# Two blocks of attention moved from a chunk's first product into its down product

**Trace summary.** How to read it: one execution, slowest core, us unless ns; L and a number is a source line. 1 busy time by engine, 2 the same in 40 slices (tenths; PEclk the granted TensorE clock), 3 DMA queues, 4 the chain that set the end, 5 groups by cost and what they waited for, 6 DMA issues and landing times.

```text
span 433.2 us, 10214 instructions
## 1 busy us (share of the span) xinstructions
PE 418.6 (97%) x3680; PEld 384.8 (89%) x3680; DVE 317.1 (73%) x1109; ACT 275.7 (64%) x885; POOL 86.6 (20%) x121
## 2 busy tenths in 40 slices
PE   7879999699999999999999999999999999999997
PEld 5557689698899989998889988998889999999997
DVE  5978969768966788288994788378894778457750
ACT  3867883957668754587767854487666954276132
POOL 2142659620002300050000500032000320023000
PEclk9999999979999999999999999999999999999999
DMA  8873220002112002300223002120211000000002
GB/s 296 313 264 92 73 76 2 0 2 73 42 53 75 2 6 72 127 2 2 76 64 101 2 3 74 58 71 2 75 50 67 2 2 2 28 29 2 0 17 94
DMA packets 24274, 25.84 MB, mean 60 GB/s; under 512 B 6048, under 2 KB 18336, under 8 KB 24224
## 3 DMA queue, kind: packets, MB, share of 16 engines
q1 hardware_dynamic: 23696, 24.93, 17.8%
q10 hardware_dynamic: 528, 0.26, 0.2%
HBM read 20.47 MB, written 4.72 MB: 58 GB/s over the span
## 4 chain that ended last, share of the span: by engine, by line
PE 78%; DVE 13%; ACT 5%; issue 2%; DMA 1%; DVEq 0%; ACTq 0%
PE bank L1019 20%; PE bank L1020 20%; PE bank L1021 20%; PE bank L993 6%; PE bank L946 5%; PE bank L962 5%; PE bank L1072 2%; DVE gate L864 2%; DVE conv L806 2%; ACT conv L593 1%; DVE wide_all L712 1%; DVE probs_all L712 1%; DVE wide_all L744 1%; ACT bank L584 1%; DMA k_all<-k_t 1%
## 5 line engine op out<-in xcount | busy, mean ns | idle before, releaser
L1019 PE MATMUL bank<-g_hi,w_hi 128*128 128x288 f32 x384 | 115.9, 302 | 0.0
L1020 PE MATMUL bank<-g_lo,w_hi 128*128 128x288 f32 x384 | 113.3, 295 | 0.0
L1021 PE MATMUL bank<-g_hi,w_lo 128*128 128x288 f32 x384 | 113.1, 295 | 0.0
L475 POOL TENSOR_TENSOR g_lo<-conv,g_hi 128x288 fp32r<-128x288 f32 x64 | 52.9, 828 | 287.6 <-ACT g_hi L606 287.5
L1019 PE MATMUL bank<-x_hi,w_hi 128*128 128x290 f32 (+1 forms) x352 | 105.2, 299 | 3.5 <-issue 3.5
L806 DVE SCALAR_TENSOR_TENSOR conv<-bank,taps,conv 128x288 f32<-128x288 f32 (+1 forms) x128 | 65.6, 514 | 55.7 <-ACT conv L593 55.4
L1020 PE MATMUL bank<-x_lo,w_hi 128*128 128x290 f32 (+1 forms) x352 | 105.2, 299 | 0.0
L1021 PE MATMUL bank<-x_hi,w_lo 128*128 128x290 f32 (+1 forms) x352 | 104.8, 298 | 0.0
L1019 PEld LDWEIGHTS bank<-g_hi,w_hi 128*128 128x128 f32 x384 | 72.2, 188 | 0.2 <-POOL g_lo L475 0.2
L1020 PEld LDWEIGHTS bank<-g_lo,w_hi 128*128 128x128 f32 x384 | 72.3, 188 | 0.0
L1021 PEld LDWEIGHTS bank<-g_hi,w_lo 128*128 128x128 f32 x384 | 72.2, 188 | 0.0
(11 more groups left out here) (63 smaller groups left out, 592.4 us busy)
## 6 DMA issues: line engine op xcount, KB each, us to landing
w_raw<-panels SPq DMA_DIRECT2D x12, 512.0 KB, 6.3
y_t<-y_sb SPq DMA_DIRECT2D x32, 144.0 KB, 1.7
q_tile<-q_t SPq DMA_DIRECT2D x16, 256.0 KB, 3.1
v_tile<-v_tiles SPq DMA_DIRECT2D x16, 256.0 KB, 2.8
k_all<-k_t SPq DMA_DIRECT2D x15, 256.0 KB, 3.8
q_tile<-q_t SPq DMA_DIRECT2D x4, 128.0 KB, 2.9
k_all<-k_t SPq DMA_DIRECT2D x4, 128.0 KB, 3.0
v_tile<-v_tiles SPq DMA_DIRECT2D x4, 128.0 KB, 2.6
```

The source lines that it names most:

```text
L475: pool.tensor_tensor(g1_lo[:, m, :], conv[n % DEPTH][:, :], g1_hi[:, m, :], ALU.subtract).then_inc(g1_lo_done, 1)
L1019: pe.matmul(out, w_hi[:, p, col:col + P], hi(k), start=start, stop=False)
L1020: pe.matmul(out, w_hi[:, p, col:col + P], lo(k), start=False, stop=False)
L1021: last = pe.matmul(out, w_lo[:, p, col:col + P], hi(k), start=False, stop=stop)
```

**Timings so far.**

| what | value |
|---|---|
| time, median of 3 runs | 434.57 us (434.03 to 435.16) |
| profiled execution, its own time | 435.01 us |
| its span | 433.2 us |
| granted TensorE clock, mean | 0.992 |
| TensorE matmul busy | 418.6 us (97%) |
| VectorE busy | 317.1 us (73%) |
| ScalarE busy | 275.7 us (64%) |
| GpSimd busy | 86.6 us (20%) |
| share of TensorE in the chain that ended last | 78% |
| share of VectorE in that chain | 13% |

**Task.**

```python
scores = where(0 <= rel < 128, q @ k.T / 8 - slope[h] * abs(rel), -1e9)   # batch 4, heads 8, seq 576, head 64
x = softmax(scores) @ v                      # (4, 576, 512)

h = maximum(x @ w_in, 0)                     # (4, 576, 1024)     "up", the first product
conv = sum(conv_w[k] * shifted(h, k - 1) for k in range(3))
x2 = (h * sigmoid(conv)) @ w_out             # (4, 576, 512)      "down"

gate = sigmoid(sum(conv_w2[k] * shifted(x2, k - 4) for k in range(5)))
y = (gate * (x2 @ w_val)) @ w_out2           # "val", then "out"
```

**Modification.** Chunk 0's slots stand at beats 1, 4, 12 and 14 instead of 1, 3, 5 and 7, and the close at beat 16 instead of 12. Slots g = 8 and 9 so come behind the whole up product and its gates, in the down product. Chunk 0's down sums no longer interleave the halves of sums 0 and 1 (0 first half, 1 first half, 0 second, 1 second); as in the other chunks, the second half of a sum follows its first.

```diff
-FIRST_SLOTS, FIRST_CLOSE = (1, 3, 5, 7), DOWN0
+FIRST_SLOTS, FIRST_CLOSE = (1, 4, 12, 14), 16
 EVEN_SLOTS, EVEN_CLOSE = (12, 14, 16, 18), 20
 ODD_SLOTS, ODD_CLOSE = (10, 12, 14, 16, 18, 20), 22
...
         def down_of(c, j):
 
             n = j - DOWN0
-            if c == 0 and n < KM:
-                return n % 2, n // 2
             return n // 2, n % 2
```

**Estimate beforehand.** TensorE's losses before about 92 us, chiefly the gap ahead of chunk 1's value product and its clock, bound the kernel. Value product near 87.1 against 86.6 plus 2.7 wins 2.1 us: 432.8 us, between 430.3 and 436.3.

**Effect.** Run time went up by 0.74%.

| kernel | median | runs | profiled span | mean clock |
|---|---|---|---|---|
| before | 434.57 us | 433.80 to 435.52 | 433.2 us | 0.992 |
| changed | 437.40 us | 437.06 to 437.74 | 435.9 us | 0.992 |

The ratio is 1.0074, with a 95% interval of 1.0049 to 1.0099: the change makes the kernel 0.74% slower.

The account below looks back on a forecast made before the run.

Parts of the forecast that it names:

- What bounded the kernel: TensorE nearly full from about 92 us; before that, the 3.45 us gap ahead of chunk 1's value product and clock cost 6.1 us.
- The new wait: Chunk 0, behind the first product: TensorE idles about 3.4 us until ScalarE copies the moved slot's first turn; down starts near 56.3.
- The step that failed: ScalarE, end of chunk 0's gates: the last g_hi, whose counterpart ended at 59.9, should end near 55.1.
- The sum: Down ends near 73.0, chunk 0's gate work near 76.4, value product starts near 87.1: 2.1 us won.
- clock term: Value product: 2.7 us of lost clock before the change, kept after it as the 1.3 us gap is too short.
- the strongest way to the other side: Down product: the 3.4 us wait drops the clock, costing 2.7 us, for 435.5 or 436.5 us; slower given 0.22.
- The forecast 2.1 us won: Value product: start near 87.1 after the change, against 86.6 plus 2.7 of lost clock before.
- VectorE's idle time: VectorE idles 3.04 us until 64.07 for the first down sum; two moved slots, 2.8 us of TensorE time each, fill it.

**Why the prediction was wrong.**

The prediction was 432.8 us, faster, with a range up to 436.3; measured were 437.40 us against 434.57, ratio 1.0074. The main cause is a wait of TensorE of 5.82 us in chunk 0 behind the first product, made by the two moved slots, and the half clock after it. With the slots moved alone the kernel took 437.07 us, ratio 1.0073; with the halves reordered alone 432.15, ratio 0.9956.

- **What bounded the kernel was read rightly.** The 3.45 us gap ahead of chunk 1's value product and the half clock after it were said to cost 6.1 us, and the gap to follow VectorE's gate work of chunk 0. The gap fell to 1.42 us (1.3 forecast) and the clock there is full.
- **The new wait was named, and was mis-sized.** The prediction had TensorE stand in the second turn of the first moved slot until ScalarE, behind the last g_hi (the high part of the last gated block), had copied the first turn, for 3.4 us; it was 5.82. TensorE's arrival was right (52.6 forecast, 52.9 measured). ScalarE's last g_hi was said to end near 55.1 and ended at 57.8. The step that failed is this one: it moved the last g_hi from 59.9 to 55.1, and left out that block 7's buffer has to be given back by GpSimd's g_lo (low part) of block 3, which stood behind a panel's split of 5.4 us. ScalarE waited 2.93 us for it. With the split moved seven beats later that wait was gone, the wait of TensorE was 2.93 us and the time 433.83 us; the same move in the kernel before changed nothing (433.92 us).
- **The clock was taken for kept, without a reason.** The sum has no clock term for the new wait, though at the forecast 3.4 us it was as long as the one that had dropped the clock before; the prediction named that loss only as the strongest way to the other side, at 435.5 to 436.5 us. The granted clock was 0.69 and 0.63 in the two stretches from 55 to 65 us, which by the pace of the matmuls (0.24 us against 0.13) is its lower level, 1.2 GHz, after idle time. With the wait filled by idle work for TensorE the clock stayed full and the kernel took 435.58 us: this term is about 2 us. A right size of the wait alone would not have mended the sum: a wait of 2.93 us was followed by the half clock too, for a loss of some 1.5 us. The Trainium skill, "TensorE: Matmul & The Clock Gate", section "What's actually happening", calls the throttled clock the default and says that activity releases it; the filled wait agrees.
- **The sum.** The down product started at 59.04 instead of the forecast 56.3, 2.7 us later; the clock took 2 us more. It ended at 77.6 instead of 73.0, VectorE's gate work of chunk 0 near 81.3 instead of 76.4, and the value product started at 91.98 instead of 87.1. The forecast 2.1 us won became 2.8 us lost: these two terms are the 437.4 - 432.8 = 4.6 us.
- **VectorE's idle time was not filled.** The moved slots were said to fill its wait of 3.04 us for the first complete down sum. It still waited 3.09 us, until 65.05, as that sum came later. With both causes of TensorE's wait taken away it did not wait for it at all.
- **The halves hold the gain.** The two parts were reckoned together, so it went unseen that the order of the halves alone shortens the gap to 1.43 us and keeps the clock, for 432.15 us, while the slots were not needed for it. By the traces the value product starts only 0.4 us sooner so; the rest of the gain is the clock. The kernel before took 432.3 to 433.0 us in the five of 53 executions in which its mean clock was 1.000. Beside the moved slots the new order of the halves gave nothing that can be measured (1.0074 with it, 1.0073 without).
- **The moved slots are not bad in themselves.** With the split late and the copy ahead of the last two g_hi down started at 53.16, and the kernel took 431.16 us, ratio 0.9921, about 1 us better than the halves alone. With either mend alone it took 433.83 and 434.08 us, the time of before.

**What to carry to other kernels.**

When work is taken out from between the steps of a pipeline, every other queue that was hidden behind it is laid bare: where buffers are used in turn, as the four convolution buffers here, follow each to the engine that gives it back, and read what stands ahead of that in its program, also on an engine that is busy for only 20% of the span. Attention work that is moved as a block drags its small copies along on the helper engine; place these where their producer is ready, not where the block stands. Try the parts of a change one by one: here one part was worth 0.5% and the other cost 0.7%. And where two kernels differ mostly by the clock, look at the granted clock of every execution and not of the traced one alone.

**What the runs showed of the hardware.**

- From the first product on (30 us and later), TensorE's granted clock fell after waits of 2.93, 3.15, 3.42, 3.45 and 5.82 us, and not after waits of 1.42 to 1.49 us; no trace has a wait between these there. In the opening, where TensorE's work is short and broken, a wait of 1.63 us near 9 us was followed by a clock of 0.50 in three traces (from 10 to 12 us in two of them, 12 to 14 in the third), and a wait of 1.60 to 1.63 us in the same place by the full clock in four others. So the length of the wait alone does not settle it.
- The fall does not come at one place. After the waits of 3.15, 3.45 and 5.82 us TensorE started at the half pace; after those of 2.93 and 3.42 us it ran at the full pace for 1.3 and 1.4 us first. What the half pace cost until it was full again went from some 1.1 us (behind 3.15) to 2.7 us (behind 3.45).
- GpSimd's four subtractions of 256 columns for one panel took 3.80 us in the changed kernel, beside two VectorE subtractions with two inputs from the same memory (0.67 and 0.69 us), and 2.81 us in the kernel before and with the split late. The Trainium skill, "GPSIMD Engine Reference", section "1. Specifications", says that GpSimd shares its way into that memory with VectorE, with contention for VectorE instructions with two such inputs. The trace agrees in kind, but no run here varied it, and so a part of 1 us of the late g_lo is put down to it only as a likely cause.
- With GpSimd's last pieces for the value product made earlier, the gap of 1.43 us ahead of it was gone, and one of 1.08 us stood 9 us further on, for a copy by ScalarE that came no earlier.
